# Adding the transposed inverse on TensorE instead of VectorE, and moving its eviction to ScalarE

## The diff under test

For each head a matmul `Xs`ᵀ·`mI16` (`mI16` is the f16 identity) now writes `XTs` into the PSUM tile first, and the correction is accumulated on top. The eviction is then a plain copy; it runs on ScalarE, after `sigmoid(n + 5)` and ahead of `g_high(n + 5)`, and VectorE's addition is gone.

```diff
@@ VectorE
-        def inverse_out(g, hf):
-            wait(dve, xf_ps, 2 * g + hf + 1)
-            hs = slice(4 * hf, 4 * hf + 4)
-            nc.vector.tensor_tensor(XF[:, hs, :], (pB, pC)[hf][:, :].rearrange("p (h t) -> p h t", h=4), XTs[:, hs, :], ALU.add).then_inc(xf_ok, 1)
-
@@ VectorE, body
                 gated(n + 5)
-            if g is not None:
-                inverse_out(g, 0)
-                inverse_out(g, 1)
             if settled(s) is not None:
@@ ScalarE
+        def inverse_out(g, hf):
+            wait(act, xf_ps, 2 * g + hf + 1)
+            nc.scalar.copy(XF[:, 4 * hf:4 * hf + 4, :], (pB, pC)[hf][:, :].rearrange("p (h t) -> p h t", h=4)).then_inc(xf_ok, 1)
+
@@ ScalarE, body
                 g_high(n + 4)
                 sigmoid(n + 5)
+            if g is not None:
+                inverse_out(g, 0)
+                inverse_out(g, 1)
             if settled(s) is not None:
                 exponentials(settled(s))
@@ TensorE, inverse_out
                 for h in range(4 * hf, 4 * hf + 4):
-                    mm = pe.matmul((pB, pC)[hf][:, (h % 4) * P:(h % 4 + 1) * P], NL[:, h, :], XTs[:, h, :], start=True, stop=True)
+                    col = (pB, pC)[hf][:, (h % 4) * P:(h % 4 + 1) * P]
+                    pe.matmul(col, Xs[:, h, :], mI16[:, :], start=True, stop=False)
+                    mm = pe.matmul(col, NL[:, h, :], XTs[:, h, :], start=False, stop=True)
                 mm.then_inc(xf_ps, 1)
```

## The program it belongs to

```python
for t in range(S):
    kt, vt, bt = (k_n[:, :, t], v[:, :, t], beta[:, :, t, None])
    y[:, :, t] = np.einsum('bhd,bhde->bhe', q[:, :, t], state)
    v_old = np.einsum('bhde,bhd->bhe', state, kt)
    state = state + bt[:, :, :, None] * np.einsum('bhd,bhe->bhde', kt, vt - v_old)
...
gate = 1.0 / (1.0 + np.exp(-(x @ w_gate)))
x2 = gate * (x @ w_val) @ w_out
...
h = np.maximum(x2[mask] @ w1[e], 0.0)
out[mask] = gate_w[mask, None] * (h @ w2[e])
```

## Baseline

| | |
|---|---|
| time, median of 3 | 1410.16 us (1409.16 to 1410.7) |
| profiled execution | 1409.16 us, span 1407.5 us |
| TensorE matmul busy | 1314.6 us, 93% |
| TensorE weight load busy | 1088.1 us, 77% |
| VectorE busy | 605.2 us, 43% |
| ScalarE busy | 430.7 us, 31% |
| GpSimd busy | 439.1 us, 31% |
| chain that ended last | PE 86%, DVE 6%, issue 2%, ACT 2% |

### Its profile

One profiled execution on the slowest core, in us unless ns is written; L12 is line 12 of the kernel. 1 busy time (PEld: TensorE's weight loads), 2 busy tenths in 40 slices (PEclk: granted clock), 3 DMA queues, 4 the chain that ended last, 5 costly groups with the idle time before them and its releaser, 6 DMA issues.

```text
span 1407.5 us, 27851 instructions
## 1 busy us (share of the span) xinstructions
PE 1314.6 (93%) x11335; PEld 1088.1 (77%) x11335; DVE 605.2 (43%) x1475; ACT 430.7 (31%) x956; POOL 439.1 (31%) x472
## 2 busy tenths in 40 slices
PE   4899999999999999999999999999569999999996
PEld 4677999999999999999999999999435555555553
DVE  1565455556556565655565555533401111111111
ACT  1345334443333433344433334332111111111110
POOL 4565322333433333323334333312222222222210
PEclk9999999999999999999999999999779999999999
DMA  4222000000000000000000000005331333311100
GB/s 137 84 87 63 18 18 30 13 29 19 30 18 24 13 30 18 18 30 13 30 18 30 18 24 7 24 2 191 103 111 42 117 119 121 123 34 33 34 26 0
DMA packets 42794, 66.86 MB, mean 48 GB/s; under 512 B 6345, under 2 KB 34929, under 8 KB 42672
## 3 DMA queue, kind: packets, MB, share of 16 engines
q1 hardware_dynamic: 36944, 54.19, 11.9%
q0 software_dynamic: 5728, 10.91, 2.7%
HBM read 55.29 MB, written 11.16 MB: 47 GB/s over the span
## 4 chain that ended last, share of the span: by engine, by line
PE 86%; DVE 6%; issue 2%; ACT 2%; POOL 1%; DMA 1%; SPq 0%; POOLq 0%; DVEq 0%
PE ps L1064 23%; PE ps L1227 12%; PE ps L1237 11%; PE ps L1076 8%; PE ps L977 6%; PE ps L1001 3%; PE ps L1029 3%; PE ps L1037 3%; PE ps L1004 2%; DVE MP L550 2%; PE ps L1246 2%; PE ps L1035 2%; PE ps L993 2%; PE ps L961 2%; PE ps L1013 1%
## 5 line engine op out<-in xcount | busy, mean ns | idle before, releaser
L1064 PE MATMUL ps<-xh,wgh 128*128 128x256 f32 x864 | 267.7, 310 | 0.0
L1064 PE MATMUL ps<-xl,wgh 128*128 128x256 f32 x864 | 243.5, 282 | 0.0
L1064 PE MATMUL ps<-xh,wgl 128*128 128x256 f32 x864 | 243.0, 281 | 0.0
L374 POOL TENSOR_TENSOR gl<-sg,gh 128x256 fp32r<-128x256 f32 x144 | 105.7, 734 | 394.1 <-ACT gh L819 394.0
L1227 PE MATMUL ps<-W,xsT 128*128 x372 | 169.5, 605 | 1.8 <-issue 0.9
L1237 PE MATMUL ps<-W,hT 128*128 x496 | 165.1, 486 | 0.9 <-ACT hT L929 0.9
L1064 PEld LDWEIGHTS ps<-xh,wgh 128*128 128x128 f32 x864 | 164.1, 190 | 1.7
L1064 PEld LDWEIGHTS ps<-xl,wgh 128*128 128x128 f32 x864 | 164.7, 191 | 0.5
L1064 PEld LDWEIGHTS ps<-xh,wgl 128*128 128x128 f32 x864 | 163.9, 190 | 0.0
L578 DVE TENSOR_TENSOR sg<-sg,ps 128x256 f32<-128x256 f32 x144 | 60.4, 419 | 217.1 <-ACT sg L815 217.1
L1237 PEld LDWEIGHTS ps<-W,hT 128*128 128x128 f32 x496 | 94.2, 190 | 73.0 <-issue 15.5
(11 more groups left out here) (181 smaller groups left out, 2350.5 us busy)
## 6 DMA issues: line engine op xcount, KB each, us to landing
W<-w_dram SPq DMA_DIRECT2D x16, 1536.0 KB, 11.5
kin<-kv_dram SPq DMA_DIRECT2D x24, 192.0 KB, 2.6
kqT<-qT_dram SPq DMA_DIRECT2D x48, 96.0 KB, 2.5
vin<-kv_dram SPq DMA_DIRECT2D x24, 192.0 KB, 2.3
x_dram<-x2r SPq DMA_DIRECT2D x24, 192.0 KB, 2.0
woT<-woT_dram SPq DMA_DIRECT2D x1, 2304.0 KB, 10.4
stage<-w_gate_dram SPq DMA_DIRECT2D x6, 384.0 KB, 3.3
stage<-w_val_dram SPq DMA_DIRECT2D x6, 384.0 KB, 3.1
```

Of the source, the lines that this page charges most:

```text
L374: pool.tensor_tensor(gl[n % 2][:, :], gp[n % 2][:, :], gh[n % 2][:, :].bitcast(F32), ALU.subtract).then_inc(gl_ok, 1)
L1064: mm = pe.matmul(ps[n % 2][:, kind * TB:(kind + 1) * TB], w[:, kind, a, cs], v[m % 2][:, a, :], start=(a == 0 and x == 0), stop=(a == KT - ...
```

## Measured

The edit cost 0.6% of the run time.

| | before | after |
|---|---|---|
| time, median of 6 | 1409.97 us (1409.16 to 1411.0) | 1418.6 us (1417.28 to 1419.94) |
| after / before | | 1.006, 95% interval 1.0047 to 1.0074 |
| span of the profiled execution | 1407.5 us | 1418.9 us |
| matmuls | 11335 | 11527 |
| TensorE matmul busy | 1314.6 us | 1324.7 us |

The kernel is slower by 8.6 us. The interval, times 1410, is 6.6 to 10.4 us. TensorE has 192 matmuls and 10.1 us of busy time more.

The account below looks back on a forecast made before the run. The prediction took TensorE to set the time where the change acts. Its terms were 1410.2 + 10.8 for the added matmuls - 0.5 hidden in the first three steps = 1420.5 us, range 1416 to 1424.

Parts of the forecast that it names:

- The price of one matmul: In inverse_out of each step: eight added f16 128x128 matmuls cost 0.45 us, priced from the residual's sixteen in 0.91 us.
- The sum: Over the whole kernel: 24 steps at 0.45 us add 10.8 us, giving 1410.2 + 10.8 - 0.5 = 1420.5 us.
- that deduction: In the first three steps, where TensorE still waits at places: up to 1.3 us may be hidden; the sum takes off 0.5.
- The eviction: At the end of each step: neither VectorE's old pair (1.28 us) nor ScalarE's new one (about 1.2 us) is on the path.
- The rival: From 130 to 950 us: VectorE's freed 1.28 us a step removes 22.1 us of mask waits, giving 1399 us; faster 0.04.

## Review

### Why the prediction was right

The forecast was 1420.5 us, slower, in a range of 1416 to 1424; the measured median was 1418.6 us against 1409.97, a ratio of 1.006 (1.0047 to 1.0074). That is 8.6 us more, with an interval of 6.6 to 10.4.

**The main cause** of the loss is TensorE's time for the added identity matmuls: 0.44 us for the eight of a step, in 21 of the 24 steps. From the fourth step on TensorE sets the length of a step, at 795 of 820 us busy, so what is added to its stream there, 168 of the 192 matmuls, is paid in full. With the matmul added and the eviction left on VectorE the kernel took 1418.95 us; with the eviction moved and no matmul added it took 1409.82 us, against 1410.46 us of the kernel before beside them. With the matmul done twice it took 1430.2 us.

**The price of one matmul** was taken from the matmuls of the residual (L1013), sixteen f16 128x128 ones in a row in 0.91 us, against 0.46 us for the eight that form the correction: 0.45 us a step. Measured over 18 steps it is 7.86 / 18 = 0.44 us. These matmuls stream at a start-to-start distance of about 0.056 us. The profile's row for half of the residual gives another figure (least, median and greatest ns):

```profile
L1013 PE MATMUL ps<-Xs,CT x192: 216/219/230, 62.7 to 933.6; 128*128 128x128 f16 x192
```

These 219 ns are the length of a pipelined operation, and would have made 42 us of 192 of them. In the Trainium skill, "TensorE: Matmul & The Clock Gate", section "Back-to-back issue gap", a stream of weight load and matmul pairs is given as about 81 ns for 128 columns, and the isolated gap as 128 / 2.4 + 2.5 ns, about 56 ns. The trace disagrees with the first and agrees with the second: here each matmul has its own weight load, and sixteen took 0.91 us. By the 81 ns the change would have cost 15.6 us, an estimate from that page (13.6 us for the 168 that are not hidden), which lies above the interval of 6.6 to 10.4 us.

**The sum** was 24 x 0.45 = 10.8 us, less 0.5 us for what the first three steps hide, so 10.3 us; 8.6 us was measured. The term that was mis-sized is that deduction: 0.5 us was taken off, and of the 1.35 us that the first three steps add at full price most was hidden. The 21 later steps alone make 21 x 0.44 = 9.2 us, inside the interval. With the matmul added in the first three steps only, the kernel took 1410.11 us against 1410.46, with an upper bound of 0.6 us of cost; and from the residual of the first step to the start of the fourth the traces have 62.15 us before and 62.21 with the matmul added, because the fourth step waits for weights that GpSimd prepares, 1.5 us before and 1.0 us with the matmul. The 0.6 us left between 9.2 and 8.6 is within what the runs resolve.

**The eviction** was said to be off the path on both engines. It is: moving it alone changed 18 steps by 0.03 us, and the kernel took 1409.82 us. VectorE's pair had ended only 0.16 us before the gram matmuls of the next step, which looks tight. It is not, because the first gram matmuls write another bank: by an estimate from the gram's 3.48 us the pair's banks are wanted 0.87 and 1.74 us after that. The ScalarE pair took 1.07 us, where 1.2 had been estimated from two copies of 587 ns; two evictions in a row overlap a little.

**The rival**, that the 1.28 us a step that VectorE gets back would move its third-level mask forward and save all 22.1 us that TensorE waits for it in mid-step, giving 1399 us, was wrong for the reason that was given. The mask follows a sigmoid and a gate product of its own step, and VectorE had been idle for 3.33 us ahead of that product. The freed time lies at the end of the step and turned into a wait there: VectorE now stands 1.50 us until TensorE's first product with the state in the next step. With the eviction moved alone, the waits for the mask were 22.0 us, and with the whole change 21.9. The chain of waits in the kernel before shows why no earlier VectorE can help:

```profile
492.45 1.15 PE ps L1064 x9
...
493.62 0.39 ACT sg L815
...
494.10 0.42 DVE sg L578
...
495.27 0.20 DVE rn L511
495.48 0.57 DVE MP L550
...
496.09 0.41 PE ps L1001 x8
```

In VectorE's program the mask (L550) stands behind the norm of the next chunk (its last part is L511), and that behind the gate product (L578), which needs ScalarE's sigmoid (L815) of a product that TensorE ended just before (L1064). The mask uses neither the norm nor the gate product: it waits for them by the order of the program alone. No run here tried another order, which is where these 22 us might be sought.

### What to carry to other kernels

Where one engine is 97% busy in a stage, expect an operation moved onto it to cost its start-to-start time, however small, and an engine relieved at half load to give nothing back unless the path goes through it at that point. Count only the steps in which that holds: the first three steps here, with other waits on the path, took the same addition almost for nothing. Price a streamed matmul by the distance between starts in a row of its like, not by the duration in the row. To measure a change of half a per cent in a kernel of equal steps, compare the distance over many steps in two traces: here 18 steps of two kernels with the same number of matmuls agreed to 0.03 us without the added matmul, and to 0.22 us with it.

### What the runs showed of the hardware that was not expected

The two profiled executions differ by 11.4 us in span, and the medians by only 8.6. One thing that varies is the clock granted in the first steps. Two windows of each trace, before and then after:

```profile
110.00:120.00 10.00, 8.64 (x138) 6.11 (x137) 4.09 (x9) 7.21 (x14) 7.11 (x6) 1.00 0.51 143
120.00:130.00 10.00, 8.30 (x53) 6.46 (x52) 5.46 (x8) 2.87 (x6) 4.35 (x3) 0.83 0.23 77
```

```profile
110.00:120.00 10.00, 8.94 (x142) 6.63 (x142) 5.83 (x15) 7.00 (x13) 6.88 (x5) 1.00 0.38 111
120.00:130.00 10.00, 8.56 (x93) 6.69 (x91) 3.93 (x6) 5.89 (x11) 6.22 (x5) 1.00 0.32 91
```

In the trace before, the granted clock was 0.83 in the second window, so TensorE ran for part of it at 1.2 and not at 2.4 GHz, after a window in which it was busy 8.64 of 10 us with short waits. In the trace after, it was granted 2.4 GHz throughout both. The price can be read at the start of the fourth step, in the trace before and in that of the kernel with the matmul added and the eviction left on VectorE, which has no dip there:

```profile
124.84 1.66 PE ps L961 x8
126.50 4.59 PE ps L977 x16
```

```profile
124.84 1.10 PE ps L961 x8
125.94 3.48 PE ps L977 x16
```

The same 24 matmuls took 6.25 and 4.58 us: the dip cost 1.7 us.

This dip makes the trace before longer, so it does not explain the gap but hides part of it. What widens the gap lies elsewhere. The trace after comes to its first residual 2.1 us later, at 64.77 and not at 62.69 us, with nothing of the change in front of it. The kernel with the matmul in the first three steps only has the same delay (64.74) and is no slower in the median. All six traces have a dip of the clock ahead of this residual: it starts between 40 and 50 us in the three that reach it at 62.4 to 62.7, and after 50 us in the three that reach it at 64.7 to 65.5. That the place of the dip is the cause is likely and not shown. Behind the last residual the trace after is 2.0 us longer, of which the change explains 0.44. From 140 to 950 us, with TensorE busy nearly all the time, no dip is seen, and there every added matmul costs the same.
